# Moving two groups of attention matmuls next to their neighbours on TensorE, with all rows read, in a fused attention and expert kernel

### What is the reference?

```python
for t in range(S):                      # _attn_ref
    y[:, :, t] = np.einsum('bhd,bhde->bhe', rt, state)
    Sa = np.einsum('bhde,bhe->bhd', state, at)
    state_decay = state * wt[:, :, None, :] - np.einsum('bhd,bhe->bhde', Sa, bt)
    state = state_decay + np.einsum('bhd,bhe->bhde', vt, kt)
...
h = (x @ w1) * (x @ w2) @ w3            # _moe_ref, d_ff 1024
x = h @ w_out
...
h = np.maximum(x @ w_in, 0.0)           # _moe2_ref, d_ff 2048
return h * h @ w_out
```

### Which lines change?

z of window n+1 is made directly behind the state's sum of window n, in the second half of `both`, and no longer as a group of its own between two expert steps of window n+1. ScalarE copies it one expert step earlier than the read, and the read waits for that copy. The turn of the state stands directly behind y. So two expert steps now follow y with its turn, and two stand between the turns of a, r and of b, k. The first half of y and the turn of the state read all 104 rows where they read the 40 rows of one head; the other rows of their operands are zero for the matmul's result.

```diff
+        def its_z(n):
+
+            return its_first(n) if n <= OPENING else its_second(n)
...
 def turn_bk(n):
-                if n > OPENING:
-                    pe.wait_ge(x_copied, n)
...
 def make_z(n):
                 if n <= OPENING:
                     pe.wait_ge(rows_copied, n + 1)
-                elif n + 1 < WINDOWS:
-                    pe.wait_ge(scaled_a, 2 * (n + 2))
-                    pe.wait_ge(r_apart, 2 * (n + 2))
                 else:
-                    pe.wait_ge(y_scaled, n)
+                    pe.wait_ge(uvT_copied, n)
...
-                        last = nc.tensor.matmul(its_first(n)[half_rows(q), x * D:(x + 1) * D], azk[half][rows, x, q, :],
+                        last = nc.tensor.matmul(its_z(n)[half_rows(q), x * D:(x + 1) * D], azk[half][rows, x, q, :],
                                                 zv[half][rows, x, q, :], start=True, stop=True)
...
 def make_u0(n):
+                elif n + 1 == WINDOWS:
+                    pe.wait_ge(y_scaled, n)
...
 def make_read(n):
+                if OPENING <= n and n + 1 < WINDOWS:
+                    pe.wait_ge(x_copied, n + 2)
...
 def make_y(n):
-                        rows = half_rows(q, D)
-                        nc.tensor.matmul(its_first(n)[rows, x * C:(x + 1) * C], st[half][rows, x, :], rbd_of(n)[rows, x, q, :],
-                                         start=x == 0, stop=False, skip_group_check=True)
+                        nc.tensor.matmul(its_first(n)[half_rows(q, D), x * C:(x + 1) * C], st[half][0:E, x, :],
+                                         rbd_of(n)[0:E, x, q, :], start=x == 0, stop=False, skip_group_check=True)
...
 def turn_state(n):
-                        last = nc.tensor.matmul(its_second(n)[rows, x * D:(x + 1) * D], sT[n % 2][rows, x, :],
-                                                ident[rows, rows], start=True, stop=True)
+                        last = nc.tensor.matmul(its_second(n)[rows, x * D:(x + 1) * D], sT[n % 2][0:E, x, :],
+                                                ident[0:E, rows], start=True, stop=True)
...
 TensorE, loop over n from OPENING
                 next(beside)
-                if OPENING < n:
-                    make_z(n)
                 next(beside)
...
                 if two:
                     add_state(n)
+                if one:
+                    make_z(n + 1)
                 next(beside)
                 make_read(n)
                 next(beside)
                 make_y(n)
-                next(beside)
                 if two:
                     turn_state(n)
+                next(beside)
                 next(beside)
...
 ScalarE, copy_x and the same loop
-                nc.scalar.copy(x_row[n % 2][:], by_head(its_first(n), slice(0, P))).then_inc(x_copied, 1)
+                nc.scalar.copy(x_row[n % 2][:], by_head(its_z(n), slice(0, P))).then_inc(x_copied, 1)
...
-                if OPENING < n:
-                    copy_x(n)
...
                 copy_uvT(n)
                 next(beside)
+                if one:
+                    copy_x(n + 1)
                 next(beside)
                 if two:
                     place_state(n)
                 next(beside)
-                next(beside)
                 if two:
                     copy_state(n)
+                next(beside)
                 next(beside)
```

### What does the profiler show before the change?

The page is one execution under the profiler, slowest core; times in us unless marked ns, Lnnn a source line. Parts: engine busy times, 40 slices in busy tenths (PEclk is TensorE's granted clock), DMA queues, the critical chain, the costliest instruction groups (busy, mean ns, idle before and its releaser), DMA issues.

```text
span 1082.9 us, 27864 instructions
## 1 busy us (share of the span) xinstructions
PE 1048.2 (97%) x11056; PEld 890.9 (82%) x11056; DVE 635.4 (59%) x999; ACT 416.7 (38%) x783; POOL 552.2 (51%) x1573
## 2 busy tenths in 40 slices
PE   6998989999999999999999999999999999999998
PEld 5776768778888888888888888888888888898897
DVE  7875366677775566665556666556656556343333
ACT  3453333444543334443334334234334224332332
POOL 4777754628557346566355575364585373500000
PEclk9998989999999999999999999999999999999999
DMA  9953586656976654666655658646648643446552
GB/s 172 192 135 83 142 175 185 161 159 183 267 200 168 170 141 130 174 153 180 155 131 150 161 143 202 153 129 149 152 143 199 160 126 111 155 153 226 172 170 74
DMA packets 268544, 172.73 MB, mean 160 GB/s; under 512 B 200832, under 2 KB 230528, under 8 KB 268416
## 3 DMA queue, kind: packets, MB, share of 16 engines
q1 hardware_dynamic: 268416, 170.96, 60.7%
HBM read 144.18 MB, written 26.74 MB: 158 GB/s over the span
## 4 chain that ended last, share of the span: by engine, by line
PE 77%; DVE 3%; issue 3%; SPq 1%; ACT 1%; DMA 1%; DVEq 0%; ACTq 0%
PE aside L860 30%; PE moe_bank L928 15%; PE moe_bank L913 9%; PE both L822 3%; PE both L723 3%; PE both L764 2%; PE both L756 2%; PE both L837 2%; PE both L833 2%; PE both L805 2%; PE both L736 1%; PE both L707 1%; PE both L813 1%; PE both L846 1%; PE both L787 1%
## 5 line engine op out<-in xcount | busy, mean ns | idle before, releaser
L662 POOL TENSOR_TENSOR inv_tmp<-blk,inv 128x60 f32<-128x60 f32 (+24 forms) x744 | 245.9, 330 | 241.7 <-DVE blk L1441 184.7
L666 POOL TENSOR_TENSOR inv<-inv,inv_tmp 128x60 f32<-128x60 f32 (+24 forms) x744 | 263.3, 354 | 58.3
L928 PE MATMUL moe_bank<-v_ring,h_hi 128*128 128x320 f32 x768 | 177.0, 318 | 0.0
L1521 DVE TENSOR_TENSOR hidden<-left 128x512 f32<-128x512 f32 x96 | 67.9, 708 | 128.4 <-ACT left L1228 128.4
L860 PE MATMUL aside<-xT_hi,w_ring 128*128 128x512 f32 x480 | 134.6, 410 | 0.0
L860 PE MATMUL aside<-x2T_hi,w_ring 128*128 128x512 f32 x480 | 132.7, 406 | 0.0
L928 PEld LDWEIGHTS moe_bank<-v_ring,h_hi 128*128 128x128 f32 x768 | 126.6, 188 | 3.3
L1509 DVE TENSOR_TENSOR h_lo<-hidden,h_hi 128x512 fp32r<-128x512 f32 x144 | 99.3, 689 | 48.1 <-ACT h_hi L1216 47.4
L1228 ACT ACTIVATE left<-aside 128x512 f32<-128x512 f32 x96 | 57.3, 597 | 170.0 <-PE aside L860 103.9
L1216 ACT CAST h_hi<-hidden 128x512 fp32r<-128x512 f32 x144 | 89.5, 621 | 78.0 <-DVE hidden L1521 38.4
L928 PE MATMUL moe_bank<-v_ring,h_lo 128*128 128x320 f32 x384 | 118.6, 309 | 0.0
(11 more groups left out here) (146 smaller groups left out, 1599.2 us busy)
## 6 DMA issues: line engine op xcount, KB each, us to landing
w_ring<-gate_rows SPq DMA_DIRECT2D x40, 640.0 KB, 4.5
w_ring<-win_rows SPq DMA_DIRECT2D x40, 640.0 KB, 4.0
v_ring<-wout_rows SPq DMA_DIRECT2D x80, 320.0 KB, 2.9
v_ring<-fold_rows SPq DMA_DIRECT2D x48, 384.0 KB, 4.3
gate_rows<-w_ring SPq DMA_DIRECT2D x8, 640.0 KB, 4.7
win_rows<-w_ring SPq DMA_DIRECT2D x8, 640.0 KB, 4.6
wout_rows<-v_ring SPq DMA_DIRECT2D x16, 320.0 KB, 4.0
stage<-in_moe_w SPq DMA_DIRECT2D x8, 512.0 KB
```

What stands on the lines that cost most here:

```text
L662: nc.gpsimd.tensor_tensor(tmp, x[:, j, 0:j].unsqueeze(2).broadcast_to([P, j, X - lo]), mine[:, j:j + 1, lo:X].broadcast_to([P, j, X - lo]) ...
L666: nc.gpsimd.tensor_tensor(mine[:, 0:j, lo:X], mine[:, 0:j, lo:X], tmp, ALU.add).then_inc(solve, 1)
L928: last = nc.tensor.matmul(bank(f"o{s}")[:, 0:M], h[at % RING][:, s * P:(s + 1) * P], weights[:, rest * M:(rest + 1) * M], start=f == 0 and ...
L1521: nc.vector.tensor_tensor(hidden[x % 2][:], left[x % 2][:], left[x % 2][:], ALU.mult).then_inc(squared, 1)
```

### How long did it take before?

| | |
|---|---|
| time, median of 3 runs | 1086.32 us (1083.43 to 1090.16) |
| profiled execution: its own time | 1085.12 us |
| its span | 1082.9 us |
| TensorE matmuls busy | 1048.2 us (97%) |
| VectorE / ScalarE / GpSimd busy | 635.4 / 416.7 / 552.2 us |
| TensorE busy from 400 to 800 us | 399.4 of 400 us |
| granted clock in each stretch from 200 us on | 1.00 |

### What was expected?

The prediction took TensorE to bound this stretch. Joined pairs 7.4 us, less 1 us at the joined step, plus 1.5 us from z's wait gave about 8 us: from 1086.3 to 1078.5 us, range 1071 to 1085.

### What happened to the run time?

New time over old: 0.9912, so faster.

| | before | after |
|---|---|---|
| time, median of 6 runs each | 1085.52 us | 1075.82 us (1073.84 to 1077.78) |
| ratio, 95% interval | 1 | 0.9912 [0.9889, 0.9935] |
| profiled execution: its own time / span | 1085.12 / 1082.9 us | 1074.58 / 1072.6 us |
| TensorE matmuls busy | 1048.2 us | 1034.4 us (96%) |

The change makes the kernel 9.7 us faster, 0.9% [0.65%, 1.1%]. The time lies inside the range of 1071 to 1085 us and 2.7 us under the predicted 1078.5 us.

What follows compares the result with a forecast made beforehand.

Steps and rivals of the forecast that it cites:

- TensorE sets the pace, and only its own time counts: On TensorE: it bounds this stretch, so only its own time or a wait opening there counts; no matmul added or removed.
- Each joined pair of groups saves 0.20 us: At z behind the state's sum (19 windows) and the turn behind y (18): 0.20 us per pair, 7.4 us in all.
- About 1 us is lost at the step between joined groups: Between the joined groups on TensorE, where the stationary width changes: about 1 us taken off the gain.
- Reading 104 rows instead of 40 costs nothing: In the widened matmuls: no cost, since the 128-row sum and 40-row turn both take 0.81 us for 32 matmuls.
- z's wait of 3.3 us mostly vanishes: z's wait for the scaled a and r, 3.3 us in total, should mostly vanish; counted as a 1.5 us gain.
- The new wait for z's copy ahead of the read costs nothing: Ahead of the read: an expert step of about 2 us stands in front and ScalarE is mostly free; counted as nothing.
- The strongest way to the slower side: Read waits about 0.8 us in 19 windows, experts' chain stumbles: 15 us lost, about 1093 us; slower by over 1%: 0.06.
- the sum of 8 us: Whole kernel: the forecast's total gain, 7.4 - 1 + 1.5, about 8 us.

### Why was the prediction right, and where it missed?

A word on the names: the turns of a, r, of b, k and of u, v are transposes of a window's operands, and the cross product multiplies them once VectorE has scaled them. A step is the time from one start to the next, and a narrow group is one whose matmuls hold 40 or 64 columns of stationary data, beside the 128 of the experts' full matmuls.

The main cause of the measured gain is borders on TensorE: every passage between the experts' full matmuls and a group of narrow ones, and every passage between narrow ones of different kinds (40 rows, or all rows), costs time on the engine that sets the pace. The change joins two lone groups to their neighbours in nearly every window, so that a way in and a way out vanish for each, and it makes the two halves of y one kind. In the 14 windows between the reads of windows 8 and 22 the same matmuls take 573.7 us instead of 582.7 us, 9.0 us less. Sums of the steps in that stretch (us; timelines of the traces; the granted clock is 1.00 in all five):

| | before | z moved alone | turn moved, rows widened, z in place | both moved, rows as before | after |
|---|---|---|---|---|---|
| whole stretch | 582.7 | 578.6 | 580.8 | 576.5 | 573.7 |
| y, both halves | 28.6 | 28.6 | 25.5 | 28.6 | 25.5 |
| state's sum and z | 24.5 | 22.8 | 24.5 | 22.8 | 22.8 |
| turn of the state | 10.3 | 10.3 | 10.0 | 10.3 | 10.0 |
| expert steps, with the waits behind them | 392.1 | 389.6 | 393.8 | 387.0 | 387.7 |
| of that, late starts of z and of the cross product | 2.0 | 1.9 | 7.1 | 2.6 | 3.4 |
| cross product | 24.3 | 24.4 | 24.3 | 24.9 | 24.9 |

A late start is the step ahead of a group less the same step where nothing is waited for. From before to after: y 3.2 us, the sum and z 1.7 us, the turn 0.4 us, the expert steps 4.4 us, less 0.6 us at the cross product; that is 9.0 us.

- *TensorE sets the pace, and only its own time counts.* Right. It is busy 97% of the span before and 96% after, and its steps add up to the gain.
- *Each joined pair of groups saves 0.20 us: 0.10 us on entering narrow matmuls, 0.10 us on leaving; 37 pairs give 7.4 us.* Right in kind, too small for each pair. (There are 36: the last z, of window 23, has no state's sum ahead of it.) The 0.10 us on each side is what the expert matmuls lose, and that came: without the late starts the expert steps are 5.8 us shorter for the 27 joins of the stretch, 0.22 us each. What the term left out is what the narrow group itself loses at its border. The last matmul of the state's sum is followed by the next start after 137 ns when an expert matmul follows, and after 32 ns when z follows. So the sum's step fell from 0.75 to 0.64 us, and z's from 1.06 to 1.04 us. A join of z is worth about 0.33 us; with z moved alone the kernel took 1081.7 us against 1087.82 us, ratio 0.9937 [0.9914, 0.996], and the stretch with its 13 such joins was 4.1 us shorter.
- *About 1 us is lost at the step between joined groups, where the stationary width changes from 40 to 64 columns.* Wrong: that step is 32 ns, about as short as the 34 ns between two pairs inside the sum. Between y and the turn the width does not change at all.
- *Reading 104 rows instead of 40 costs nothing.* Right as far as it goes: a pair of matmuls takes 56 ns either way. But it was put down as a term of zero, and this is where it missed. With 40 rows the first half of y was of another kind than the second half, and the passage between them cost 0.12 us (146 + 80 ns against 50 + 54 ns for the same two steps). Widening it, and the turn with it, makes y and the turn one run of one kind. y fell from 2.04 to 1.82 us, 3.2 us over the stretch. With the rows alone put back to 40 the time was 1081.3 us, ratio 0.9941 [0.9924, 0.9959], against 0.9912 [0.9889, 0.9935] for the whole change and 0.9899 [0.9884, 0.9914] for the same change with one transpose moved on VectorE, and the stretch was 2.8 us longer. That is no better than z moved alone (1081.7 us); in the traces joining the turn with 40 rows gives 2.1 us of the stretch, and the wider rows give 2.8 us more.
- The Trainium skill's page "TensorEngine Tiling (Array Packing)", section "Tiling Modes", states under its key properties: "Mode switching requires drain: Changing tiling mode (not just tile) drains the TensorE". This case's traces fit it: a passage between 40-row and all-row matmuls takes 0.12 us more, while changing the stationary width from 40 to 64 columns with all rows took no time that shows (32 ns). That the time is a drain no run here shows.
- *z's wait of 3.3 us mostly vanishes, worth 1.5 us, and nothing is set against it.* The first half is right: the wait is gone. The second is wrong: TensorE reaches the turn of b, k about 1 us sooner behind the turn of a, r, and VectorE, with expert work ahead in its list, is late with the scaled b, k. The cross product's wait grew from 3.2 to 6.9 us, and the turn of u, v waits 3.5 us once where it waited 1.1 us. All waits together grew from 30.1 to 33.2 us. In the 14 windows of the stretch the waits that the profile lists are short, 0.8 us before and 1.3 us after, but the late starts read from single steps grew from 2.0 us (z and the cross product) to 3.4 us (the cross product alone), and a late cross product itself takes 1.81 instead of 1.70 us: 4 did before, 10 after. Together that is 2.0 us lost in the stretch.
- *The new wait for z's copy ahead of the read costs nothing.* Right: the read waits for nothing in the trace after, and its old wait for the state's sum (1.1 us) is gone. It is gone with z moved alone as well, and still there with the turn moved alone: z now stands for 1.04 us between the sum and the read.
- *The strongest way to the slower side, 0.8 us of waiting at each read, did not happen.* The read has no wait in the trace after; ScalarE is busy 39% of the span and copies z in time.

So the sum of 8 us came out close to the measured 9.7 us in part by luck, because terms missed in both directions. An estimate from the traces: 36 joins at 0.22 us give 7.7 us, close to the 7.4 us that were put down; the borders inside the attention's own groups, put at a loss of 1 us, give 0.37 us a window (5.2 us in the 14 windows), 6.6 us in 18; and the waits, put at a gain of 1.5 us, cost 2.0 us in the stretch and 2.7 us up to 343 us (29.2 us before, 31.9 us after). That is 9.6 us of the 10.3 us between the two traces' spans. The waits up to 343 us, with the z of window 9 that now lies ahead of the read of window 8, are by the same estimate why that read comes no sooner (342.4 us before, 342.6 us after). From 168 to 343 us TensorE waits 6.6 us before and 8.3 us after, and the mean granted clock is 1.00 before and 0.98 after, after a dip to 0.74 from 140 to 160 us that only the kernel before shows and two of 0.91, from 220 to 240 and from 280 to 300 us, that only the changed one shows. How much the lower clock takes was not tried.

In the traces the two moves are worth more together than apart: in the stretch z moved alone gains 4.1 us, the turn moved alone with its wider rows 1.9 us, and both 9.0 us. The times do not show it (0.9937 times 0.9979 is 0.9916, against 0.9912 [0.9889, 0.9935]). With the turn moved and z in its old place the kernel took 1085.02 us against 1087.82 us, ratio 0.9979 [0.9958, 1.0], though its steps were as short as in the full change. z then waited 10.7 us for the scaled a instead of 3.3 us, because the turn's group used to stand behind the first expert step after y and had given VectorE time for the work that this step brings: from the step's start to the turn of a, r it was 4.66 us, and is 3.70 us with the turn moved. Moving z away takes out the waiter. What is left to pay, the later cross product, is smaller (5.9 us of waiting with z moved alone, 6.9 us with both, 3.2 us before), and is not due to the turn of the solve's inverse, which VectorE makes ahead of the scaling of b, k: with that moved behind the scaling of b, k the wait stayed (6.8 us against 6.9 us), as did the time (ratio 0.9899 [0.9884, 0.9914]).

### What carries over to other kernels?

Where TensorE is full and small matmuls stand among large ones, count the passages between kinds of tiles, not only the matmuls, and give neighbours the same kind: here a matmul over all rows with zeros in the unused ones ran as fast as one over 40 rows and took a border away. Read the price of a border on both of its sides, in the last step of the group as well as in the first of the next, and from start to start, since durations of pipelined matmuls hide it. Then look at who used the removed group as time to finish: here, taking a group from between two others moved a wait to the next one that needs VectorE's result. Compare stretches that hold the same instructions, since a moved group can cross the mark from which one counts.

### What did the runs show of the hardware that was not expected?

- A passage between 40-row and 128-row matmuls within one group costs 0.12 us (226 ns for the two steps against 104 ns), although the number of rows makes no difference to the pace inside (56 ns for a pair).
- An isolated narrow group has four costs, read from single starts: the last expert matmul ahead of it steps 239 instead of 147 ns, the first pair inside is 20 to 30 ns longer, the last narrow matmul is followed after 133 to 160 instead of 31 to 50 ns, and the first expert matmul behind steps 334 instead of 230 ns. Together about 0.32 us, more than half again of what the expert matmuls alone show.
- Not all of that belongs to narrow matmuls. Behind the turn of a, r (104 columns wide, full rows) an expert block also starts slowly (its first step is 314 ns; five matmuls step 1.24 us, against 1.16 us behind other expert matmuls), but the expert matmuls ahead of such a group do not lose: 0.69 to 0.70 us for three of them, against 0.77 to 0.80 us ahead of a narrow group, and the turn's last matmul is followed after 28 ns.
- A group that was kept waiting can itself run slower: the cross product's 16 matmuls took 1.81 us from start to start wherever they started late, and 1.70 us where they did not (10 and 4 of 14 windows after, 4 and 10 before).
